# Six tiles of 512 tokens for the second sequence and a mixed row of widths for the third and fourth, in a fused DFT, channel-mix and expert kernel

## The chip, the cores and the metric

One core of one Trainium2 chip runs the whole program. The metric is the time of one execution in device microseconds (us), as a median over several executions. The engines are PE (TensorE; PEld is its loading of stationary operands), DVE (VectorE), ACT (ScalarE), POOL (GpSimd) and SP (SyncE, which issues most DMAs).

## The reference

Three blocks follow each other, over 4 sequences of 3072 tokens with 256 channels. The router at the end sees the tokens in order.

```
X = fft over tokens, then over channels; x = real part           # 4 x 3072 x 256
xk = mu_k * x + (1 - mu_k) * x_prev ; xr likewise with mu_r
k = relu(xk @ w_k)                       # 256 -> 1024
x = sigmoid(xr @ w_r) * (k * k @ w_v)    # 1024 -> 256
x = x.reshape(12288, 256)
expert = argmax(x @ w_gate)              # 8 experts
# each expert takes the first 384 tokens that choose it, in order of the tokens
h = relu(disp @ w1) ; y = h @ w2         # per expert: 384 x 256 -> 1024 -> 256
out[i] = gate_w[i] * y[expert[i], pos[i]] if token i was kept, else 0
```

A token that comes after its expert's 384 rows are full gets a row of zeros, so once all eight experts are full no later token changes the output.

## The kernel before

**Tiles.** The DFT puts one sequence after the other into `xt` (channels on the partitions, tokens along the free axis). The channel mix and the router then walk over tiles of tokens. `TILES`, `WIDTH`, `OFFSET` (L46 to L51) give them: tiles 0 to 5 are the first sequence with 512 tokens each, tiles 6 to 13 the second with 384 each, tiles 14 to 21 the third with 384, and so on. Routing works on groups of 128 tokens (`GROUPS_IN`, `GROUPS_BEFORE`).

**One tile on PE.** In the order of the program: the first two of eight `up` blocks (product with `w_k`, 6 matmuls of the tile's width each, in three terms of a split into high and low parts); between them the routing of the tile before (`route_rows`: transposes L1443 and scores L1453; `route_counts`: L1464 and L1466); 12 matmuls for the gate (`gate_in`); six more `up` blocks, and eight `down` blocks of 6 matmuls (product with `w_v`). That is 48 + 12 + 48 = 108 matmuls whose moving operand is as wide as the tile, by L310, L1492 and, in the first tile of a sequence, L1505 and L1508 (`first_ups`; there the routing follows both blocks).

**DVE and ACT in a tile.** Each of the eight blocks is `relu` on ACT, `squares` on DVE (L1173), `square_high` on ACT (L831) and `low` on DVE (L1168). DVE also mixes the next tile's input (`difference`, `mix`, `low_part`: 2, 4 and 4 instructions), multiplies with the gate (`gate_out`, L1187, 2 instructions, the last thing that PE's routing of the tile waits for), and does the router's choice in some twenty small instructions (`route_choose`, `route_place`, `route_carry`). Each engine has its program written out in order, with semaphores between them.

**The next sequence.** Its DFT is spread over the last five tiles of the sequence in front (`stage_of`: PAIRING, PAIRING2, STEP1, STEP2, STEP3, counted from the end). In the first sequence alone, tiles 2 to 5 also split a quarter each of the first expert's weights (`up0_part`, one 128x512 instruction on ACT and one on DVE).

**The way out.** `walk` goes over all tiles in a fixed order. From tile 6 on (3072 tokens are the least in which eight experts can be full, `may_be_full`), each engine, after the first part of tile n, waits until the router has counted all tokens up to tile n - 1, loads the count of the least filled expert and branches:

```
before(n)
if may_be_full(n):
    eng.wait_ge(routed, n + 2)
    eng.load(fewest, least[0:1, n + 1:n + 2])
    ...
    eng.br_lt(fewest, cap, on_true=f"stay_{name}_{n}", on_false=f"leave_{name}_{n}")
...
after(n)
```

Below 384 it stays and does the rest of the tile; otherwise it leaves for the expert stage, whose work does not depend on the tiles. PE's first work there is a transposition (`turn`, L1683).

Of the kernel before, what the change touches and what calls it, by code (L numbers as in the profile page):

```python
# [18 lines left out]
P = 128  # L19
# [23 lines left out]
TOK = 512  # L43
GRP = TOK // P
NARROW = 3 * P
TILES = [SEQ // TOK] + [SEQ // NARROW] * (BATCH - 1)  # L46
NTILE = sum(TILES)
NTOK = BATCH * SEQ
PLACES = [(b, t) for b in range(BATCH) for t in range(TILES[b])]
WIDTH = [SEQ // TILES[b] for b, t in PLACES]  # L50
OFFSET = [t * (SEQ // TILES[b]) for b, t in PLACES]  # L51
GROUPS_IN = [w // P for w in WIDTH]
GROUPS_BEFORE = [sum(GROUPS_IN[:n]) for n in range(NTILE + 1)]
CHANNELS = list(range(P)) + [P] + list(range(DIM - 1, P, -1))
SPLIT = P + EXPERTS
STRIP = 32
# [47 lines left out]
def build(nc, ins, out, cap):  # L104
# [106 lines left out]

    lb = banks[7]
    row_banks = [banks[6], vb[0]]
    PAIRS = GRP // 2
    counts = lb[:, 2 * SPLIT:2 * SPLIT + (GRP + 1) * EXPERTS]

    second_in = sem("second_in")
# [321 lines left out]
    with ctx:  # L539
        with nc.Block("main") as block:  # L540
# [132 lines left out]
            @block.gpsimd  # L673
            def _(pool):
                nc.gpsimd.memset(warm[:, :], 0.0).then_inc(setup, 1)
                nc.gpsimd.memset(blank[:, 0:ROW - 1], 0.0).then_inc(setup, 1)
                nc.gpsimd.memset(blank[:, ROW - 1:ROW], FAR).then_inc(setup, 1)
                nc.gpsimd.memset(least[:, 0:2], 0).then_inc(routed, 2)
                nc.gpsimd.memset(gate_w[:, :, :], 0.0).then_inc(gate_blank, 1)
                nc.gpsimd.memset(rows[:, :, :], 0.0).then_inc(rows_free, 1)  # L680
                nc.gpsimd.memset(padded[:, :, :], 0.0)
                for i, (h, cols) in enumerate(WK_PIECES):
                    pool.wait_ge(wk_high, i + 1)
                    nc.gpsimd.tensor_tensor(wk[:, 1, h, cols], raw_wk[:, h, cols], wk[:, 0, h, cols].bitcast(fp32), ALU.subtract).then_inc(wk_split, 1)
                pool.wait_ge(wv_in, 16)
                nc.gpsimd.tensor_copy(wv[:, 0, WV_HALVES[1], :], raw_wv[:, WV_HALVES[1], :]).then_inc(wv_high, 1)
                pool.wait_ge(wv_high, len(WV_HALVES))
                for part in WV_QUARTERS:
                    nc.gpsimd.tensor_tensor(wv[:, 1, part, :], raw_wv[:, part, :], wv[:, 0, part, :].bitcast(fp32), ALU.subtract).then_inc(wv_split, 1)
                pool.wait_ge(consts_in, 16 * CONSTS)  # L690
                pool.wait_ge(x_high, len(MIXED))
                nc.gpsimd.tensor_copy(earlier[:, :], small[:, 0:P])
                nc.gpsimd.tensor_copy(ones[:, :], small[:, P:2 * P])
                nc.gpsimd.tensor_copy(token[:, :], token0).then_inc(tables, 1)
                pool.wait_ge(slots_blank, 16)

                def route(m):
                    if m > 0:
                        pool.wait_ge(scattered, 16 * GROUPS_BEFORE[m])
                        pool.sem_inc(rows_free, 1)  # L700
                    pool.wait_ge(row_copied, CREDIT + PAIRS * (m + 1))
                    pool.wait_ge(slots_ready, m + 1)
                    if may_be_full(m):
                        pool.wait_ge(first_rows_in, 16 * needed_at(m))
                    for g in range(GROUPS_IN[m]):
                        nc.gpsimd.indirect_dma_start(  # L706
                            out=slots_dram,
                            out_offset=bass.IndirectOffsetOnAxis(ap=slot[:, g:g + 1], axis=0),
                            in_=rows[:, g, :], in_offset=None,
                            bounds_check=SLOTS - 1, oob_is_err=False,  # L710
                        ).then_inc(scattered, 16)

                def before(n):
                    if n > 0:
                        route(n - 1)

                walk(pool, before, lambda n: None, lambda: route(NTILE - 1), lambda n: pool.sem_inc(waits_held, 1))

                for left in (te_full, act_left, dve_left, sp_left):
                    pool.wait_ge(left, 1)  # L720
                pool.wait_ge(out_zeroed, 16 * ZEROED)
                for e in range(EXPERTS):
                    i = e % 2
                    for j in range(SP):
                        pool.wait_ge(ye_ready, SP + e * SP + j + 1)
                        nc.gpsimd.indirect_dma_start(  # L726
                            out=out, out_offset=bass.IndirectOffsetOnAxis(ap=who[:, i, j:j + 1], axis=0),
                            in_=ye[:, i, j, :], in_offset=None,
                            bounds_check=NTOK - 1, oob_is_err=False,
                        ).then_inc(written[i], 16)  # L730
            @block.scalar
            def _(act):
# [81 lines left out]
                def rows_out(m, k):  # L814
                    if k == 0:
                        act.wait_ge(rows_free, m + 1)
                    act.wait_ge(rows_full, m * PAIRS + k + 1)
                    groups = pair(m, k)
                    into = rows[:, groups, 0:2 * SPLIT].rearrange("p g (h c) -> p g h c", h=DH)[:, :, :, 0:P]
                    held = row_banks[k].rearrange("p (g h c) -> p g h c", g=2, h=DH)[:, 0:groups.stop - groups.start]  # L820
                    nc.scalar.activation(into, held, ACT.Copy).then_inc(row_copied, 1)  # L821

                def route(m):
                    for k in range(PAIRS):
                        rows_out(m, k)

                def square_high(n, f):
# [17 lines left out]
                def before(n):  # L845
                    if opens(n):
                        hidden(n, 0)
                        hidden(n, 1)
                        if n > 0:
                            route(n - 1)  # L850
                    else:
                        rows_out(n - 1, 0)
                        hidden(n, 0)
                        rows_out(n - 1, 1)
                        hidden(n, 1)
                    if n == 0:
                        hidden(n, 2)
                        hidden(n, 3)
                    if opens(n):
                        gates(n)  # L860
# [498 lines left out]
            def _(pe):  # L1359
# [46 lines left out]
                def step3_edge(seq, n):  # L1406

                    pe.wait_ge(ze_ready, len(TRIPLES) * (seq + 1))
                    pe.wait_ge(row_copied, CREDIT + PAIRS * n)
                    last_k = z[:, :, ZO + P]  # L1410
                    for j in range(JS):
                        done = mm(edge_bank[0:N2, j:JOWN:JS], m_even[:, j:SCOLS:JS], last_k, start=True, stop=True)
                    done.then_inc(edge_full, 1)
# [147 lines left out]
                def down(n, f):  # L1561
                    pe.wait_ge(squared, CREDIT + n * FT + f + 1)
                    if f == 0:
                        pe.wait_ge(x3_done, DH * (n + 1))
                        pe.wait_ge(row_copied, CREDIT + PAIRS * n)
                        if n == 0:
                            pe.wait_ge(hb_drained, CREDIT + len(opening_banks))
                            pe.wait_ge(wv_split, len(WV_QUARTERS))
                    for h in range(DH):
                        cut = slice(h * P, (h + 1) * P)  # L1570
                        done = product(pe, vb[h][:, 0:WIDTH[n]], [(wv[:, 0, f, cut], wv[:, 1, f, cut], k2_at(0, n, f), k2_at(1, n, f))],
                                       first=f == 0, last=f == FT - 1)
                        if f == FT - 1:
                            done.then_inc(v_full, 1)
                    if f < FT - 1:
                        done.then_inc(k2_used, 1)
                    else:
                        pe.sem_inc(k2_used, 1)
# [28 lines left out]
                def after(n):  # L1607
# [12 lines left out]
                    if stage == STEP1:  # L1620
                        step1(seq, later_pairs, 0)
                    elif stage == STEP2:
                        step2(seq, later_pairs, 0)
                    elif stage == STEP3:
                        pe.wait_ge(row_copied, CREDIT + PAIRS * n)
                        step3(seq, later_quads, 1)
                    up(n, 5)
                    if stage == STEP3:
# [81 lines left out]
                AHEAD = len(hbe)  # L1710

                def leave(n):
                    pe.wait_ge(row_copied, CREDIT + PAIRS * n)
                    turn(0, 0, 0)
                    pe.wait_ge(act_left, 1)
                    for f in range(AHEAD):
# [56 lines left out]
```

## Time and profile before

| what | value |
|---|---|
| median of 3 runs | 585.71 us (585.43 to 585.9) |
| profiled execution | 584.71 us, of which the profile's span is 582.9 us |
| busy share of the span: PE, PEld, DVE, ACT | 98%, 89%, 77%, 55% |

The profiled execution took 1.8 us more than its span; that part lies outside the trace. Times below are microseconds from the span's start. Matmuls overlap, and the length given for one is longer than the time from one to the next, so the work of PE is read here from the starts of its weight loads, one for each matmul.

### The profile page before, as it was taken

To read this page: it belongs to the slowest core of one execution; us is meant where nothing else is said; L and a number is where in the kernel's file an instruction comes from. 1 tells how busy PE (TensorE), PEld (TensorE's weight loads), DVE (VectorE), ACT (ScalarE), POOL (GpSimd) and SP (SyncE) were. 2 spreads that over 40 slices of the span, in tenths; PEclk is the share of its full clock that TensorE was granted. 3 is DMA by queue.
4 is the path that set the end of the run, shared out by engine and by line. 5 is a ranking of instruction groups with operands and counts; after the bars stand their busy time and mean duration, and the time that the engine had idled before them with its cause. 6 is when DMAs were issued, how large, how long until landed. Compare 5 with 4: busy or idle time off the path is not lost.

```text
span 582.9 us, 10466 instructions
## 1 busy us (share of the span) xinstructions
PE 571.7 (98%) x3528; PEld 517.4 (89%) x3528; DVE 449.8 (77%) x1140; ACT 320.9 (55%) x718; POOL 95.5 (16%) x101
## 2 busy tenths in 40 slices
PE   8999999999999999999999999999999999999996
PEld 4978888888888899999999999999998999999995
DVE  4689898978777689978998877778887677776672
ACT  2675546453645655654565454656648566675561
POOL 1610302020202002220122020202202222012221
PEclk9999999999999999999999999999999999999999
DMA  8419975251510004401111010016205854355000
GB/s 305 165 52 175 337 286 200 73 184 54 186 60 24 3 1 143 167 11 59 35 38 34 3 31 2 4 31 215 66 1 187 337 184 133 130 186 200 28 29 27
DMA packets 42076, 63.89 MB, mean 110 GB/s; under 512 B 4486, under 2 KB 31703, under 8 KB 42012
## 3 DMA queue, kind: packets, MB, share of 16 engines
q1 hardware_dynamic: 38268, 56.59, 30.5%
q0 software_dynamic: 3744, 6.52, 3.2%
q8 instruction: 31, 0.51, 0.4%
q14 instruction: 33, 0.27, 0.2%
HBM read 40.60 MB, written 26.63 MB: 115 GB/s over the span
## 4 chain that ended last, share of the span: by engine, by line
PE 88%; DVE 5%; issue 2%; ACT 2%; SPq 1%; DMA 1%; POOLq 0%; DVEq 0%; ACTq 0%
PE bank L310 55%; PE bank L1736 7%; PE bank L1492 6%; PE bank L1737 4%; PE bank L1391 3%; PE bank L1403 2%; PE bank L1443 2%; PE bank L1376 2%; PE bank L1453 1%; DMA first_partner<-in_x 1%; PE bank L1683 1%; DVE square L1173 1%; DVE xk_raw L1037 1%; DVE xt L1022 1%; ACT k L831 1%
## 5 line engine op out<-in xcount | busy, mean ns | idle before, releaser
L310 PE MATMUL bank<-k,wv 128*128 128x384 f32 (+1 forms) x768 | 159.0, 357 | 0.0
L310 PEld LDWEIGHTS bank<-k,wv 128*128 128x128 f32 x768 | 137.0, 188 | 11.3
L310 PE MATMUL bank<-xk,wk 128*128 128x384 f32 (+1 forms) x564 | 119.6, 357 | 0.0
L706 POOL DMA_INDIRECT dispatched<-rows,slot x54 | 57.8, 1070 | 344.5 <-DVE slot L1144 332.9
L310 PEld LDWEIGHTS bank<-xk,wk 128*128 128x128 f32 x564 | 100.1, 188 | 7.5
L836 ACT ACTIVATE relu<-bank 128x384 f32<-128x384 f32 (+1 forms) x130 | 68.6, 530 | 68.3 <-PE bank L310 52.6
L1173 DVE TENSOR_TENSOR square<-relu 128x384 f32<-128x384 f32 (+1 forms) x129 | 78.3, 609 | 28.2 <-ACT relu L836 23.4
L831 ACT ACTIVATE k<-square 128x384 fp32r<-128x384 f32 (+1 forms) x129 | 72.3, 561 | 17.1 <-DVE square L1173 16.9
L1168 DVE TENSOR_TENSOR k<-square,k 128x384 fp32r<-128x384 f32 (+1 forms) x128 | 77.2, 603 | 3.5 <-ACT k L831 3.5
L1736 PE MATMUL bank<-down_w,he 128*128 128x512 f32 x184 | 65.8, 399 | 0.0
L1337 DVE SCALAR_TENSOR_TENSOR he<-bank,he 128x384 fp32r<-128x384 f32 x64 | 35.7, 557 | 30.3 <-ACT he L956 29.6
L1737 PE MATMUL bank<-down_w,he 128*128 128x256 f32 x184 | 51.6, 281 | 0.0
L956 ACT ACTIVATE he<-bank 128x384 fp32r<-128x384 f32 x64 | 31.5, 492 | 33.6 <-PE bank L310 29.2
L726 POOL DMA_INDIRECT out_rows<-ye,who x24 | 23.3, 973 | 115.2 <-DVE ye L1353 111.3
L1492 PE MATMUL bank<-xk,wk 128*128 128x384 f32 (+1 forms) x168 | 41.5, 371 | 0.0
L1736 PEld LDWEIGHTS bank<-down_w,he 128*128 128x128 f32 x184 | 34.5, 188 | 7.5
L310 PE MATMUL bank<-xr,wr 128*128 128x384 f32 (+1 forms) x186 | 38.3, 354 | 0.0
L821 ACT ACTIVATE rows<-bank 128x512 f32<-128x512 f32 (+1 forms) x32 | 16.8, 530 | 37.8 <-PE bank L1443 37.8
L310 PEld LDWEIGHTS bank<-xr,wr 128*128 128x128 f32 x186 | 33.2, 188 | 2.5
L1737 PEld LDWEIGHTS bank<-down_w,he 128*128 128x128 f32 x184 | 34.8, 189 | 0.0
L812 ACT ACTIVATE xr<-xr_raw 128x384 fp32r<-128x384 f32 (+1 forms) x34 | 19.1, 563 | 24.7 <-DVE xr_raw L1037 24.5
L1492 PEld LDWEIGHTS bank<-xk,wk 128*128 128x128 f32 x168 | 28.7, 188 | 1.7
(160 smaller groups left out, 838.5 us busy)
## 6 DMA issues: line engine op xcount, KB each, us to landing
out_rows<-blank SPq DMA_DIRECT2D x16, 768.0 KB, 4.4
raw_up<-in_moe_w SPq DMA_DIRECT2D x8, 1024.0 KB, 5.3
raw_down<-in_moe_w SPq DMA_DIRECT2D x8, 1024.0 KB, 8.9
got<-dispatched SPq DMA_DIRECT2D x18, 409.5 KB, 3.1
x_area<-in_x SPq DMA_DIRECT2D x12, 384.0 KB, 5.9
y<-in_x SPq DMA_DIRECT2D x9, 384.0 KB, 7.7
dispatched<-blank SPq DMA_DIRECT2D x1, 3276.0 KB, 22.5
first_partner<-in_x SPq DMA_DIRECT2D x3, 384.0 KB, 6.3
```

The lines of the kernel that those rows point to most:

```text
L310: done = nc.tensor.matmul(bank, w, x, start=first and i == 0, stop=last and i == len(terms) - 1)
L706: nc.gpsimd.indirect_dma_start(out=slots_dram, out_offset=bass.IndirectOffsetOnAxis(ap=slot[:, g:g + 1], axis=0), in_=rows[:, g, :], in_of ...
L726: nc.gpsimd.indirect_dma_start(out=out, out_offset=bass.IndirectOffsetOnAxis(ap=who[:, i, j:j + 1], axis=0), in_=ye[:, i, j, :], in_offset ...
L831: nc.scalar.activation(k2_at(0, n, f), square[:, f % 2, 0:WIDTH[n]], ACT.Copy).then_inc(k2_high, 1)
L836: nc.scalar.activation(relu[:, f % 2, 0:WIDTH[n]], up_bank(n, f)[:, 0:WIDTH[n]], ACT.Relu).then_inc(hb_drained, 1)
L956: nc.scalar.activation(he[:, 0, f, :], hbe[f % 3][:, 0:cap], ACT.Relu).then_inc(he_high, 1)
L1168: nc.vector.tensor_tensor(k2_at(1, n, f), square[:, f % 2, 0:WIDTH[n]], k2_at(0, n, f).bitcast(fp32), ALU.subtract).then_inc(squared, 1)
L1173: nc.vector.tensor_tensor(square[:, f % 2, 0:WIDTH[n]], relu[:, f % 2, 0:WIDTH[n]], relu[:, f % 2, 0:WIDTH[n]], ALU.mult).then_inc(square_ ...
L1337: nc.vector.scalar_tensor_tensor(he[:, 1, f, :], hbe[f % 3][:, 0:cap], 0.0, he[:, 0, f, :].bitcast(fp32), ALU.max, ALU.subtract).then_inc( ...
L1492: done = mm(hb[f % 2][:, 0:WIDTH[n]], *terms[k], start=k == 0, stop=k == len(terms) - 1)
L1736: mm(both(ybe[j]), he[:, 0, f, cut], down_w[i][:, :, f, :], start=f == 0, stop=False, skip_group_check=True)
L1737: done = mm(ybe[j][:, DIM:2 * DIM], he[:, 1, f, cut], down_w[i][:, 0, f, :], start=False, stop=f == FT - 1, skip_group_check=True)
```

## The change

The second sequence gets six tiles of 512 tokens in place of eight of 384. The third and fourth get ten tiles each, of 384, 256, 256, 384, 256 tokens, twice. The tables that follow from the widths are computed from a list of widths, and the number of row copies of a tile, so far always two, becomes one for a tile of 256 (`PAIRS_IN`). Nothing else is changed. The tiles of the changed kernel are written with a prime below: 0' to 5' are the first sequence, 6' to 11' the second (512 each), 12' has 384 tokens (up to token 6528), 13' 256 (up to 6784), 14' 256 (up to 7040), 15' 384.

```diff
 NARROW = 3 * P
-TILES = [SEQ // TOK] + [SEQ // NARROW] * (BATCH - 1)
+MIXED_WIDTHS = [NARROW, 2 * P, 2 * P, NARROW, 2 * P] * 2
+WIDTHS = [[TOK] * (SEQ // TOK)] * 2 + [MIXED_WIDTHS] * (BATCH - 2)
+TILES = [len(widths) for widths in WIDTHS]
 NTILE = sum(TILES)
...
-WIDTH = [SEQ // TILES[b] for b, t in PLACES]
-OFFSET = [t * (SEQ // TILES[b]) for b, t in PLACES]
+WIDTH = [WIDTHS[b][t] for b, t in PLACES]
+OFFSET = [sum(WIDTHS[b][:t]) for b, t in PLACES]
...
+PAIRS_IN = [(g + 1) // 2 for g in GROUPS_IN]
+PAIRS_BEFORE = [sum(PAIRS_IN[:n]) for n in range(NTILE + 1)]
...
-                    pool.wait_ge(row_copied, CREDIT + PAIRS * (m + 1))
+                    pool.wait_ge(row_copied, CREDIT + PAIRS_BEFORE[m + 1])
...
-                        rows_out(n - 1, 1)
+                        if PAIRS_IN[n - 1] > 1:
+                            rows_out(n - 1, 1)
```

The same replacement of `PAIRS * n` by `PAIRS_BEFORE[n]` is made on PE and ACT.

What that does to the order is seen on PE. First, tile 15 of before, the second of the third sequence, from its first matmuls to the branch (`xk,wk` are the up blocks, `small,x` the transposes, `x,gate_w` the scores, `padded` the counts, `xr,wr` the gate):

```order
L1492 MATMUL bank<-xk,wk 128x384 x2
L1443 MATMUL bank<-small,x 128x128 x3
L1453 MATMUL bank<-x,gate_w 32x96 x8
L1443 MATMUL bank<-small,x 128x128 x3
L1492 MATMUL bank<-xk,wk 128x384 x8
L1464 MATMUL bank<-padded,ones 128x32 x3
L1466 MATMUL bank<-padded,earlier 128x24
L1492 MATMUL bank<-xk,wk 128x384 x2
L310 MATMUL bank<-xr,wr 128x384 x6
L448 TENSOR_LOAD least
```

The same place of the change, tile 13' (line numbers are 3 or 4 higher there):

```order
L1496 MATMUL bank<-xk,wk 128x256 x2
L1447 MATMUL bank<-small,x 128x128 x3
L1457 MATMUL bank<-x,gate_w 32x96 x8
L1447 MATMUL bank<-small,x 128x128 x3
L1496 MATMUL bank<-xk,wk 128x256 x8
L1468 MATMUL bank<-padded,ones 128x32 x3
L1470 MATMUL bank<-padded,earlier 128x24
L1496 MATMUL bank<-xk,wk 128x256 x2
L313 MATMUL bank<-xr,wr 128x256 x6
L451 TENSOR_LOAD least
```

The up and gate matmuls are 256 wide; the routing between them still has the three groups of the 384 tokens in front.

Second, PE in tile 14', the tile behind that one, from its routing to the branch and, on the way out, the first work of the expert stage (`small,got`):

```order
L1447 MATMUL bank<-small,x 128x128 x2
L1457 MATMUL bank<-x,gate_w 32x64 x8
L1447 MATMUL bank<-small,x 128x128 x2
L1496 MATMUL bank<-xk,wk 128x256 x8
L1468 MATMUL bank<-padded,ones 128x24 x2
L1470 MATMUL bank<-padded,earlier 128x16
L1496 MATMUL bank<-xk,wk 128x256 x2
L313 MATMUL bank<-xr,wr 128x256 x6
L451 TENSOR_LOAD least
L454 COMPARE_AND_BRANCH
L456 BRANCH_PREFETCH_HINT
L1687 MATMUL bank<-small,got 128x128 x6
```

Here the routing too is a group shorter, two in place of three; the number of instructions in the up and gate parts is the same as in any other tile.

## Rows read from the trace of the kernel before

**Rows 1.** The page: busy time and share of engines, and the chain that ended last.

```profile
PE 571.7 (98%) x3528; PEld 517.4 (89%) x3528; DVE 449.8 (77%) x1140; ACT 320.9 (55%) x718; POOL 95.5 (16%) x101
...
PE 88%; DVE 5%; issue 2%; ACT 2%; SPq 1%; DMA 1%; POOLq 0%; DVEq 0%; ACTq 0%
```

**Rows 2.** Groups by form: relu at two widths: count, then busy us and mean ns.

```profile
L836 ACT ACTIVATE relu<-bank 128x384 f32<-128x384 f32 x82 | 40.0, 491 | 39.6 <-PE bank L310 29.4 <-PE bank L1492 5.6 <-PE bank L1508 1.8
L836 ACT ACTIVATE relu<-bank 128x512 f32<-128x512 f32 x48 | 28.6, 597 | 28.7 <-PE bank L310 23.2 <-PE bank L1492 5.1 <-PE bank L1535 0.4
```

**Rows 3.** Timeline of PE: runs of 36 and 24 matmuls: start, us, engine, instruction, count.

```profile
200.11 8.12 PEld L310 LDWEIGHTS bank<-k,wv 128*128 128x128 f32 x36
222.72 6.25 PEld L310 LDWEIGHTS bank<-k,wv 128*128 128x128 f32 x36
...
574.82 3.03 PE L310 MATMUL bank<-down_w,he 128*128 128x256 f32 x24
```

**Rows 4.** Timeline of PE's weight loads: the first of tiles 1 to 7, 10, 11, 14 to 16.

```profile
56.87 0.41 PEld L1492 LDWEIGHTS bank<-xk,wk 128*128 128x128 f32 x2
...
83.24 0.41 PEld L1492 LDWEIGHTS bank<-xk,wk 128*128 128x128 f32 x2
...
109.61 0.41 PEld L1492 LDWEIGHTS bank<-xk,wk 128*128 128x128 f32 x2
...
142.41 0.41 PEld L1492 LDWEIGHTS bank<-xk,wk 128*128 128x128 f32 x2
...
174.73 0.41 PEld L1492 LDWEIGHTS bank<-xk,wk 128*128 128x128 f32 x2
...
208.27 0.76 PEld L1505 LDWEIGHTS bank<-xk,wk 128*128 128x128 f32 x4
...
228.96 0.36 PEld L1492 LDWEIGHTS bank<-xk,wk 128*128 128x128 f32 x2
...
289.76 0.36 PEld L1492 LDWEIGHTS bank<-xk,wk 128*128 128x128 f32 x2
...
310.29 0.36 PEld L1492 LDWEIGHTS bank<-xk,wk 128*128 128x128 f32 x2
...
390.82 0.71 PEld L1505 LDWEIGHTS bank<-xk,wk 128*128 128x128 f32 x4
...
411.46 0.36 PEld L1492 LDWEIGHTS bank<-xk,wk 128*128 128x128 f32 x2
...
431.73 0.36 PEld L1492 LDWEIGHTS bank<-xk,wk 128*128 128x128 f32 x2
```

**Rows 5.** Groups by form on DVE: one instruction at three widths.

```profile
L1173 DVE TENSOR_TENSOR square<-relu 128x384 f32<-128x384 f32 x81 | 45.2, 560 | 10.5 <-ACT relu L836 7.2
L1173 DVE TENSOR_TENSOR square<-relu 128x512 f32<-128x512 f32 x48 | 33.1, 691 | 17.6 <-ACT relu L836 16.2
...
L1316 DVE TENSOR_TENSOR up_low<-raw_up,up_high 128x256 fp32r<-128x256 f32 x24 | 8.3, 417 | 0.0
```

**Rows 6.** Timeline of DVE in tile 8: start, us, instruction, and idle time before it.

```profile
249.07 1.07 DVE L1187 TENSOR_TENSOR x<-gate_r,bank 128x384 f32<-128x384 f32 x2 [1.37 <-PE bank L310]
...
255.17 0.16 DVE L1155 TENSOR_TENSOR next_slot<-next_slot,bank 128x8 f32<-128x8 f32 x1 [0.40 <-issue]
...
267.10 1.14 DVE L1037 SCALAR_TENSOR_TENSOR xr_raw<-xr_raw,mu_r,xt 128x384 f32<-128x384 f32 x2
269.34 1.07 DVE L1187 TENSOR_TENSOR x<-gate_r,bank 128x384 f32<-128x384 f32 x2 [1.10 <-PE bank L310]
```

**Rows 7.** Timeline of tile 16 up to the way out.

```profile
434.96 0.14 PEld L1464 LDWEIGHTS bank<-padded,ones 128*128 128x128 bf16 x3 [0.16 <-DVE padded L1117]
...
435.47 0.16 DVE L1135 TENSOR_REDUCE least<-base 128x1 int32<-128x8 f32 x1
...
436.38 0.75 PEld L1683 LDWEIGHTS bank<-small,got 128*128 128x128 f32 x6
```

**Rows 8.** DMA issues of the page: count, KB each, median us to landing.

```profile
y<-in_x SPq DMA_DIRECT2D x9, 384.0 KB, 7.7
```

More of the change, by code:

```diff
@@ L213, in build @@
     row_banks = [banks[6], vb[0]]
-    PAIRS = GRP // 2
     counts = lb[:, 2 * SPLIT:2 * SPLIT + (GRP + 1) * EXPERTS]
@@ L816, in rows_out @@
                         act.wait_ge(rows_free, m + 1)
-                    act.wait_ge(rows_full, m * PAIRS + k + 1)
+                    act.wait_ge(rows_full, PAIRS_BEFORE[m] + k + 1)
                     groups = pair(m, k)
@@ L823, in route @@
                 def route(m):
-                    for k in range(PAIRS):
+                    for k in range(PAIRS_IN[m]):
                         rows_out(m, k)
@@ L1408, in step3_edge @@
                     pe.wait_ge(ze_ready, len(TRIPLES) * (seq + 1))
-                    pe.wait_ge(row_copied, CREDIT + PAIRS * n)
+                    pe.wait_ge(row_copied, CREDIT + PAIRS_BEFORE[n])
                     last_k = z[:, :, ZO + P]
@@ L1564, in down @@
                         pe.wait_ge(x3_done, DH * (n + 1))
-                        pe.wait_ge(row_copied, CREDIT + PAIRS * n)
+                        pe.wait_ge(row_copied, CREDIT + PAIRS_BEFORE[n])
                         if n == 0:
@@ L1624, in after @@
                     elif stage == STEP3:
-                        pe.wait_ge(row_copied, CREDIT + PAIRS * n)
+                        pe.wait_ge(row_copied, CREDIT + PAIRS_BEFORE[n])
                         step3(seq, later_quads, 1)
@@ L1712, in leave @@
                 def leave(n):
-                    pe.wait_ge(row_copied, CREDIT + PAIRS * n)
+                    pe.wait_ge(row_copied, CREDIT + PAIRS_BEFORE[n])
                     turn(0, 0, 0)
```

## The prediction, made before the changed kernel ran

> **What bounds the kernel now.** I read the page first. PE is busy for 98% of the span, and the chain of work that ended last runs over PE for 88% of it; DVE holds 5% [rows 1]. So a tile costs what PE needs for it, plus the places where DVE comes late. Next, how many tiles ran. The groups by form show 48 relus of 512 columns, six tiles of eight, and 82 of 384 [rows 2]: ten whole tiles and two blocks of an eleventh. The kernel left in tile 16, with 3072 + 10 x 384 = 6912 tokens routed. It had looked at 6528 (in tile 15) and stayed. Then the rate of PE. Thirty-six loads from 200.11 up to the next row at 208.27 give 0.2267 us for a matmul of 512 columns; from 222.72 to 228.96 they give 0.1733 for 384 [rows 3, 4]. The difference is 0.0533 for 128 columns, so a line through both gives 0.120 at 256, and 24 matmuls of that width took 3.03 us, at most 0.126 each with the tail of the last in it [rows 3]. Last, the starts of the tiles [rows 4]. Lengths in the first sequence: tile 1 26.37, tile 2 26.37, tile 3 32.80, tile 4 32.32, tile 5 33.54. With 384: tile 6 20.69, tile 14 20.64, tile 15 20.27, and tile 16 up to the way out 4.65, from 431.73 to 436.38 [rows 4, 7]. The whole second sequence took 390.82 - 208.27 = 182.55 [rows 4].
>
> **The tokens that are left out.** Where between 6528 and 6912 the last expert became full is not in the trace. It follows from the reference and its inputs: the least chosen expert has 373 rows at token 6528, its 384th is token 6705, and it has 387 at 6784, the end of tile 13'. So the changed kernel leaves in tile 14', with 128 tokens fewer, after 14 whole tiles in place of 16.
>
> **A: the second sequence.** Tiles 7' to 11' have the widths and the DFT stages that tiles 1 to 5 have, so I take those lengths: 26.37 + 26.37 + 32.80 + 32.32 + 33.54 = 151.40. Tile 6' has no twin. It stands, as tile 6 does, behind a STEP3 tile of 512 tokens, and routes the same four groups; its 108 wide matmuls are 128 columns wider: 20.69 + 108 x 0.0533 = 26.45. Together 177.85 against 182.55: **4.70 us gained**. The gain is two tiles' routing and their fixed parts; the columns are the same. Two things differ from the first sequence. The tiles from 6' on have the branch, at which DVE paused for 0.40 us in tile 8 [rows 6]; tiles 2 to 5 had the `up0_part`, one instruction of about 0.69 us by the square of the same size [rows 5]. These nearly cancel on DVE, except in 7', for which tile 1 is the model without either. PE shows no price of the branch: tiles 15 and 1 differ by 6.10 us [rows 4], and the columns explain 5.76 of that, with a fourth group to route for the rest. I take nothing. Bounds: below, the stall that a late DVE made in the second sequence, tile 10 with 310.29 - 289.76 = 20.53 against 20.27 [rows 4], six times, 1.6 us; above, 0.5 us, less than the `up0_part` of one tile that tile 11' no longer has in its last stretch.
>
> Loads move too. The DFT input of the third sequence is still fetched by SP in the first tile of the second, but is paired in the second tile (7'), not the fourth. That leaves some 25 us between issue and use where the median landing took 7.7 [rows 8], and the first sequence has the same distance. If that cover failed, each late chunk would hold DVE for what is left of 7.7. I cost it at nothing.
>
> **B: tile 12'.** It has 384 tokens behind a STEP3 tile of 512, as tile 6, so 20.69, where tile 14 took 20.64: **0.05 lost**.
>
> **C: tile 13'.** It takes the place of tile 15 with 20.27. If PE alone set its length, 108 matmuls would save 5.76: 14.5, the lower bound. But ten of these stand in front of `route_counts`, and there PE already waits 0.16 us for DVE's one-hot rows at 384 columns [rows 7]; those ten cannot gain, which gives 15.0. Now DVE. In tile 8 it needed from 249.07 (its `gate_out`) to 267.10 + 1.14 = 268.24 for everything up to the next `gate_out`, and then waited 1.10 for PE [rows 6]. That is 19.17 us. Twenty-six of its instructions in that stretch have the tile's width (8 squares, 8 lows, 2 differences, 4 mixes, 4 low parts). From 512 to 384 one loses 0.131 us, and 417 ns at 256 against 560 say 0.14 [rows 5]; with 0.133 the stretch shrinks by 3.46 to 15.7. So in this tile DVE is no longer ahead of PE, and what is late next is `gate_out`, behind which stand PE's transposes of the routing in 14'. I take 15.5, near the row of DVE, a little less because some of its waits in tile 8 were for PE: **4.77 us gained**. Bounds: 14.5 and 16.2, which is DVE's 15.7 and one more pause of the branch's kind.
>
> VectorE: DVE Perf Modes in the Trainium skill (The TRN2 errata) speaks against this tile: it charges each instruction from SBUF a fixed latency, asks for at least 512 elements to spread it, and gives an fp32 tensor_tensor (N + 151)/0.96 ns. That is 424 ns at 256, and the trace's 417 agrees. Were each such length paid in full, without the overlap that the starts in tile 8 show, an estimate from that page is 26 x 0.424 us and some 5 us for the rest of DVE's instructions, about 16 us; the sum by it would be 0.5 us worse.
>
> **D: the way out.** From the start of tile 16 to PE's first expert work were 4.65 us. In 14' 18 matmuls shrink, 0.96 in all, of which ten again sit in front of the wait; routing has a group fewer. But after the least count (435.47 + 0.16) the branch must be read, and PE had work until 436.38 in the meantime [rows 7]; with shorter gate matmuls it may stand there. I take 4.1, **0.55 gained**; bounds 0 and 1.3 (0.96 and about 0.3 for the group).
>
> **The sum.** 4.70 - 0.05 + 4.77 + 0.55 = 9.97, say 10.0. The expert stage behind it is the same program, 146.5 us from 436.38 to the span's end, and I cost it at nothing. The profiled execution of 584.71 becomes 574.7. The runs' median is 1.00 above that execution, so **575.7 us**.
>
> **Rivals.** First, one that ends slower: 14' is not the last tile. The branch there leaves only if the least filled expert has 384 or more; with 383 the rest of 14' (15.5 in all, in place of 4.1) and the head of 15' (about 4.65) are run: 16.0 us more, 591.7. Three rows of margin (387 to 384) decide it. The run of before, which left at the first look after token 6705, speaks against it. 3 in 100.
>
> Second: DVE sets the pace in the 512 tiles of the second sequence as well. For it speaks that tile 10 lost 0.26 when DVE had more to do; against it that tiles 1 to 5 hold PE with a similar DVE load. Six times the 0.40 pause, 2.4 us, and tile 13' at 16.2, 0.7 more: 578.8. 8 in 100.
>
> Third: the tile count is worth nothing, the second sequence costs the same per token at either width, as it would if the fixed part of a tile were hidden elsewhere. Then A is 0 and the time 580.4. The lengths of tiles 1 and 15 speak against it: 51.5 and 52.8 ns for a token [rows 4]. 3 in 100.
>
> **How the numbers follow.** My forecast has 85 in 100, the rivals 3, 8 and 3, and 1 is left for what I did not think of, on the slow side. With all upper bounds the gain is 5.2 - 0.05 + 5.8 + 1.3 = 12.2, or 573.5; with all lower ones 3.1 - 0.05 + 4.1 + 0 = 7.1, or 578.6. The range is 573.6 to 578.8, which takes in the second rival and leaves out about 1 in 10. This kernel's runs lie within 0.1% of each other, so 0.2% (1.2 us) is about what can be told from no change. Faster by more than that: 0.95; the same: 0.01; slower: 0.04.
>
> **What would show it.** In the changed trace: 96 relus of 512 columns (12 tiles of eight), 8 of 384, and 10 of 256 (one tile and two blocks). Tile 6' should start at 208.3 as tile 6 did, 12' at about 386.1, 13' at 406.8, 14' at 422.3, and PE's first expert work at 426.4. In 13' DVE should wait hardly at all before `gate_out`. A start of 12' after 387.5 would show the second or third rival; 18 or more relus of 256 columns the first. An expert stage that is not 146.5 us long would be a cost that I left out.

## The result, and the profile after

The changed kernel takes 575.49 us (median of 6 runs, 574.81 to 577.14) against 585.81 (6 runs, 585.13 to 587.65): a ratio of 0.9827, 95% interval 0.9806 to 0.9848. The forecast was 575.7. The execution whose profile is shown took 577.14, the longest of the six, for a reason that lies outside the tiles and is looked for below.

Relu of the changed kernel by form, as in [rows 2] (count, busy us, mean ns):

```profile
L839 ACT ACTIVATE relu<-bank 128x512 f32<-128x512 f32 x96 | 57.2, 598 | 62.1 <-PE bank L313 50.6 <-PE bank L1496 10.2 <-PE bank L1512 0.7
...
L839 ACT ACTIVATE relu<-bank 128x384 f32<-128x384 f32 x8 | 3.8, 486 | 4.9 <-PE bank L313 2.5 <-PE bank L1512 2.3
...
L839 ACT ACTIVATE relu<-bank 128x256 f32<-128x256 f32 x10 | 3.8, 377 | 2.4 <-PE bank L313 1.2 <-PE bank L1496 1.2
```

Twelve tiles of 512, one of 384, one of 256 and two blocks of the next: it left in tile 14', after 6784 tokens. The page, as in [rows 1]:

```profile
PE 563.9 (98%) x3275; PEld 484.1 (84%) x3275; DVE 433.2 (75%) x1044; ACT 310.3 (54%) x669; POOL 95.2 (17%) x100
...
PE 93%; DVE 3%; issue 2%; DMA 1%; ACT 1%; SPq 0%; POOLq 0%; DVEq 0%; ACTq 0%
```

PE is still the engine that sets the end, now over 93% of the chain. The starts of the tiles, as in [rows 4] and [rows 7] (timeline of PE's weight loads: start, us, then the wait before in brackets):

```profile
208.16 0.87 PEld L1509 LDWEIGHTS bank<-xk,wk 128*128 128x128 f32 x4
...
234.71 0.41 PEld L1496 LDWEIGHTS bank<-xk,wk 128*128 128x128 f32 x2
...
386.30 0.76 PEld L1509 LDWEIGHTS bank<-xk,wk 128*128 128x128 f32 x4
...
407.00 0.36 PEld L1496 LDWEIGHTS bank<-xk,wk 128*128 128x128 f32 x2
...
411.32 0.77 PEld L313 LDWEIGHTS bank<-xr,wr 128*128 128x128 f32 x6 [0.22 <-issue]
...
422.19 0.31 PEld L1496 LDWEIGHTS bank<-xk,wk 128*128 128x128 f32 x2
...
426.20 0.64 PEld L1687 LDWEIGHTS bank<-small,got 128*128 128x128 f32 x6 [0.27 <-issue]
...
432.90 0.30 PEld L313 LDWEIGHTS bank<-xe,up_high 128*128 128x128 f32 x2 [2.15 <-issue]
```

| stretch | before | forecast | after |
|---|---|---|---|
| second sequence | 182.55 | 177.85 | 178.14 |
| first tile of the third (384) | 20.64 | 20.69 | 20.70 |
| tile 15 (384) or 13' (256) | 20.27 | 15.5 | 15.19 |
| the way out | 4.65 | 4.1 | 4.01 |
| first expert work begins at | 436.38 | 426.41 | 426.20 |
| from there to the span's end | 146.5 | 146.5 | 149.1 |

The tiles gave 10.18 us, 0.2 more than forecast. In this execution 2.6 us of that were lost again behind them: PE stood for 2.15 us before the first of its expert code (the row at 432.90), where before it had stood 0.97. The windows of this stretch (start and end, us, PE busy, PEld busy, DVE, ACT, POOL, the granted clock, DMA share, GB/s) show what followed:

```profile
426.20:432.00 5.80, 4.44 (x24) 3.67 (x24) 2.91 (x10) 4.72 (x12) 1.95 (x2) 1.00 0.08 16
432.00:436.00 4.00, 3.07 (x10) 3.10 (x11) 1.77 (x5) 0.88 (x3) 0.00 (x0) 0.65 0.51 150
436.00:440.00 4.00, 4.00 (x22) 3.98 (x22) 2.73 (x8) 2.40 (x7) 0.00 (x0) 0.93 0.56 217
```

After the pause PE ran at the lower of its clock's two levels, 1.2 in place of 2.4 GHz, for some 3.5 us, then at full speed again until its work was done.

DVE in tile 13', as in [rows 6]:

```profile
406.85 1.07 DVE L1191 TENSOR_TENSOR x<-gate_r,bank 128x384 f32<-128x384 f32 x2 [1.72 <-PE bank L313]
...
421.36 0.87 DVE L1041 SCALAR_TENSOR_TENSOR xr_raw<-xr_raw,mu_r,xt 128x256 f32<-128x256 f32 x2
422.15 0.78 DVE L1191 TENSOR_TENSOR x<-gate_r,bank 128x256 f32<-128x256 f32 x2
```

From one `gate_out` to the next are 15.30 us, and no idle time is left before the second, where tile 8 still had 1.10. PE, for its part, stood 0.22 us at the branch inside the tile (the row at 411.32). Which of the two set the 15.19 us is asked below.

### The profile page after: what moved, and what is told of

Read it like the earlier page. It is cut to its first block, busy times and chain, and to the rows that moved or that the text cites. A ratio compares the mean times of both kernels' runs of the same rounds, so it can differ in the third digit from the quotient of the medians.

```text
span 575.3 us, 9691 instructions
## 1 busy us (share of the span) xinstructions
PE 563.9 (98%) x3275; PEld 484.1 (84%) x3275; DVE 433.2 (75%) x1044; ACT 310.3 (54%) x669; POOL 95.2 (17%) x100
## 3 DMA queue, kind: packets, MB, share of 16 engines
q0 software_dynamic: 3696, 6.52, 3.2%
## 4 chain that ended last, share of the span: by engine, by line
PE 93%; DVE 3%; issue 2%; DMA 1%; ACT 1%; SPq 0%; POOLq 0%; DVEq 0%; ACTq 0%
PE bank L313 59%; PE bank L1740 7%; PE bank L1496 5%; PE bank L1741 4%; PE bank L1395 3%; PE bank L1380 3%; PE bank L1407 3%; PE bank L1447 2%; PE bank L1457 1%; DMA first_partner<-in_x 1%; PE bank L1687 1%; PE bank L1509 1%; DVE xt L1026 1%; PE bank L1700 0%; PE bank L1697 0%
## 5 line engine op out<-in xcount | busy, mean ns | idle before, releaser
L313 PE MATMUL bank<-k,wv 128*128 128x512 f32 (+2 forms) x672 | 154.5, 380 | 0.0
L313 PE MATMUL bank<-xk,wk 128*128 128x512 f32 (+2 forms) x492 | 116.1, 382 | 0.0
L839 ACT ACTIVATE relu<-bank 128x512 f32<-128x512 f32 (+2 forms) x114 | 64.7, 571 | 69.4 <-PE bank L313 54.4
L313 PEld LDWEIGHTS bank<-xk,wk 128*128 128x128 f32 x492 | 88.4, 188 | 15.6
L1177 DVE TENSOR_TENSOR square<-relu 128x512 f32<-128x512 f32 (+2 forms) x113 | 74.3, 660 | 32.8 <-ACT relu L839 29.3
L834 ACT ACTIVATE k<-square 128x512 fp32r<-128x512 f32 (+2 forms) x113 | 68.1, 602 | 14.7 <-DVE square L1177 14.2
L1172 DVE TENSOR_TENSOR k<-square,k 128x512 fp32r<-128x512 f32 (+2 forms) x112 | 73.6, 657 | 2.9 <-ACT k L834 2.9
L1496 PE MATMUL bank<-xk,wk 128*128 128x512 f32 (+1 forms) x144 | 38.3, 389 | 0.0
L313 PE MATMUL bank<-xr,wr 128*128 128x512 f32 (+2 forms) x162 | 37.1, 376 | 0.0
L824 ACT ACTIVATE rows<-bank 128x512 f32<-128x512 f32 (+1 forms) x27 | 15.7, 591 | 38.3 <-PE bank L1447 38.3
L313 PE MATMUL bank<-xe,up_high 128*128 128x384 f32 x112 | 29.7, 347 | 1.9 <-DVE he L1341 1.9
```

Source lines behind the costliest of these rows:

```text
L313: done = nc.tensor.matmul(bank, w, x, start=first and i == 0, stop=last and i == len(terms) - 1)
L834: nc.scalar.activation(k2_at(0, n, f), square[:, f % 2, 0:WIDTH[n]], ACT.Copy).then_inc(k2_high, 1)
L839: nc.scalar.activation(relu[:, f % 2, 0:WIDTH[n]], up_bank(n, f)[:, 0:WIDTH[n]], ACT.Relu).then_inc(hb_drained, 1)
L1172: nc.vector.tensor_tensor(k2_at(1, n, f), square[:, f % 2, 0:WIDTH[n]], k2_at(0, n, f).bitcast(fp32), ALU.subtract).then_inc(squared, 1)
L1177: nc.vector.tensor_tensor(square[:, f % 2, 0:WIDTH[n]], relu[:, f % 2, 0:WIDTH[n]], relu[:, f % 2, 0:WIDTH[n]], ALU.mult).then_inc(square_ ...
L1496: done = mm(hb[f % 2][:, 0:WIDTH[n]], *terms[k], start=k == 0, stop=k == len(terms) - 1)
```

## The experiments

All are edits of the changed kernel. Tile lengths come from the profile of each, as in the table above. The runs were made in three groups, each beside the kernel before, whose median was 585.53 us in the first (the halves, the late look, 384-256-128), 585.80 in the second (512-128, the pause) and 584.78 in the third (the narrow tile first).

**The two halves.** The second sequence alone, and the mixed row alone:

```diff
-WIDTHS = [[TOK] * (SEQ // TOK)] * 2 + [MIXED_WIDTHS] * (BATCH - 2)
+WIDTHS = [[TOK] * (SEQ // TOK)] * 2 + [[NARROW] * (SEQ // NARROW)] * (BATCH - 2)
```

```diff
-WIDTHS = [[TOK] * (SEQ // TOK)] * 2 + [MIXED_WIDTHS] * (BATCH - 2)
+WIDTHS = [[TOK] * (SEQ // TOK)] + [[NARROW] * (SEQ // NARROW)] + [MIXED_WIDTHS] * (BATCH - 2)
```

> One half of the change alone: six tiles of 512 for the second sequence, the third and fourth in eights of 384 as before. It leaves after 6912 tokens, as before, so no token is saved. Theory (PE sets the pace, two tiles' routing and fixed parts are saved): the second sequence takes 178.1 us as in the changed kernel, and the time is 585.8 - 4.5 = 581.3. Rival (DVE's pause at the branch eats the gain of wider tiles): 583.5 or more. Rival (the width is worth nothing): 585.8.

> The other half alone: eight tiles of 384 for the second sequence, the mixed row for the third and fourth. Theory: it leaves after 6784 tokens, gains 5.1 us on the tile of 256 and 0.6 on the way out: 580.1. Rival (the width is worth nothing, all of the gain is the 128 tokens and two fewer looks): 575.8. Rival (the halves help each other, so that neither alone gives its part): above 581.

Measured: 581.03 us (ratio 0.9918, 0.9899 to 0.9938) and 580.39 (0.9916, 0.9895 to 0.9937), beside 585.53 for the kernel before. That is 4.5 and 5.1 us, 9.6 together, where the whole change gave 10.3 in its own comparison: the halves add up, with 0.7 us left over, less than the spread of the runs. Weight loads of the first:

```profile
208.19 0.87 PEld L1509 LDWEIGHTS bank<-xk,wk 128*128 128x128 f32 x4
...
386.07 0.76 PEld L1509 LDWEIGHTS bank<-xk,wk 128*128 128x128 f32 x4
...
406.76 0.36 PEld L1496 LDWEIGHTS bank<-xk,wk 128*128 128x128 f32 x2
...
427.03 0.36 PEld L1496 LDWEIGHTS bank<-xk,wk 128*128 128x128 f32 x2
...
431.69 0.75 PEld L1687 LDWEIGHTS bank<-small,got 128*128 128x128 f32 x6
```

The second sequence takes 177.88, forecast 177.85, and the two tiles of 384 behind it 20.69 and 20.27, as before. Of the second:

```profile
411.73 0.36 PEld L1496 LDWEIGHTS bank<-xk,wk 128*128 128x128 f32 x2
...
426.97 0.31 PEld L1496 LDWEIGHTS bank<-xk,wk 128*128 128x128 f32 x2
...
430.98 0.64 PEld L1687 LDWEIGHTS bank<-small,got 128*128 128x128 f32 x6 [0.28 <-issue]
```

Its tile of 256 takes 15.24 and its way out 4.01, as in the whole change. The rival of a width that is worth nothing falls with both.

**The look at the least count.** The first look after 6144 tokens, so the six tiles of the second sequence have none:

```diff
-        return GROUPS_BEFORE[n] * P >= SLOTS
+        return GROUPS_BEFORE[n] * P >= 2 * SEQ
```

> The changed kernel with the first look at the least count in the thirteenth tile (after 6144 tokens) in place of the seventh: six looks and branches on every engine are gone, and nothing else. Theory (the branch costs PE nothing in a tile of 512): 575.5, within 0.3, and tiles of the second sequence as long as before to 0.1 us. Rival (DVE's pause of 0.4 us at each branch is paid): 573.1. If PE itself stands at the branch for 0.2 us as in the tile of 256: 574.3.

Measured: 574.75 us (0.9813, 0.9793 to 0.9832), an interval that overlaps that of the changed kernel. Its weight loads:

```profile
208.06 0.87 PEld L1509 LDWEIGHTS bank<-xk,wk 128*128 128x128 f32 x4
...
386.16 0.76 PEld L1509 LDWEIGHTS bank<-xk,wk 128*128 128x128 f32 x4
```

178.10 against 178.14: six looks cost PE nothing in tiles of 512, and the rival that has DVE's pause paid there falls. The median is 0.75 us below the 575.5 that was expected within 0.3, so the number missed; but the first expert work begins at 426.18 in this profile and at 426.20 in the one above, so what the medians differ by is not in the tiles.

**Who sets the pace of the tile of 256.** The tile behind it becomes 128 wide, which takes 128 columns off eight of DVE's instructions in it (those that prepare the next tile):

```diff
-MIXED_WIDTHS = [NARROW, 2 * P, 2 * P, NARROW, 2 * P] * 2
+MIXED_WIDTHS = [NARROW, 2 * P, P] * 4
```

> The third and fourth sequence in tiles of 384, 256, 128, four times: the kernel leaves after the same 6784 tokens, but from the beginning of a tile of 128, not 256. Theory (PE sets the pace of the tile of 256, with DVE just in time): that tile stays at 15.2 us, the way out shrinks by 0.3 to 0.5 us of its 4.0, and the time is 575.1. Rival (DVE sets the pace of the tile of 256): eight of its instructions there are 128 columns narrower, 1.06 us, so the tile falls to about 14.8 and the time is 574.7. Rival (a tile of 128 cannot load its weights as fast, so the way out does not shrink): 575.5.

Measured: 574.88 us (0.9816, 0.9796 to 0.9837). DVE at the end of the tile of 256, then PE's starts of that tile and the next:

```profile
421.35 0.61 DVE L1041 SCALAR_TENSOR_TENSOR xr_raw<-xr_raw,mu_r,xt 128x128 f32<-128x128 f32 x2
422.94 0.78 DVE L1191 TENSOR_TENSOR x<-gate_r,bank 128x256 f32<-128x256 f32 x2 [0.98 <-PE bank L313]
```

```profile
407.78 0.36 PEld L1496 LDWEIGHTS bank<-xk,wk 128*128 128x128 f32 x2
...
422.98 0.31 PEld L1496 LDWEIGHTS bank<-xk,wk 128*128 128x128 f32 x2
```

DVE now waits 0.98 us for PE, and the tile still takes 15.20. So PE set the pace and DVE was just in time; the rival by DVE falls. The way out, which the theory had 0.3 to 0.5 us shorter, did not shrink (3.99 against 4.01): there the other rival held.

**The other side of that edge.** The narrow tile first, so that it prepares one of 384:

```diff
-MIXED_WIDTHS = [NARROW, 2 * P, 2 * P, NARROW, 2 * P] * 2
+MIXED_WIDTHS = [2 * P, NARROW, P] * 4
```

> The third and fourth sequence in tiles of 256, 384, 128, four times: again 6784 tokens before the way out, but the narrow tile first. Theory (a tile of 256 costs more than its columns only where a routed tile with more groups and the branch stand in its head on PE; as the first tile of a sequence it has twelve gate matmuls to cover both): the tile of 256 takes 20.70 - 5.76 = 14.9, that of 384 some 20.0 with a group fewer to route, 34.9 against 35.9, and the way out stays at 4.0: 574.4. Rival (DVE is late behind the third step of the DFT and a narrow first tile cannot hide it): 15.5 or more for the first tile and no gain, 575.4.

A miss: 575.80 us (0.9839, 0.9823 to 0.9856). PE's weight loads:

```profile
386.01 0.65 PEld L1509 LDWEIGHTS bank<-xk,wk 128*128 128x128 f32 x4
...
402.16 0.30 PEld L1496 LDWEIGHTS bank<-xk,wk 128*128 128x128 f32 x2
403.55 0.20 PEld L1447 LDWEIGHTS bank<-small,x 128*128 128x128 f32 x2 [1.09 <-DVE x L1191]
...
423.02 0.36 PEld L1496 LDWEIGHTS bank<-xk,wk 128*128 128x128 f32 x2
```

The tile of 256 takes 16.15, not 14.9, and PE then waits 1.09 us for `gate_out`: 37.01 for the two tiles in place of 35.89. DVE at the end of the tile:

```profile
402.03 1.14 DVE L1041 SCALAR_TENSOR_TENSOR xr_raw<-xr_raw,mu_r,xt 128x384 f32<-128x384 f32 x2
403.09 0.74 DVE L1191 TENSOR_TENSOR x<-gate_r,bank 128x256 f32<-128x256 f32 x2
```

The rival's forecast of no gain holds, but not its reason: DVE did not come late out of the third step, since before the `gate_out` at 385.76 it had waited 1.23 us for PE. It fell behind inside the tile, and no idle time is left before the `gate_out` at 403.09. Eight instructions 128 columns wider are 8 x 0.133 = 1.06 us on DVE, about what PE waits; the same eight made narrower had left DVE waiting 0.98. This tile differs from 13' in more than that: it is the first of its sequence, routes four groups, and PE waits in it for ACT and DVE besides (0.33 and 0.41 us). So the two runs suggest that the tile of the change stands on the edge between them; how much of the miss comes from the eight instructions is not shown.

**Narrower still.** 512 and 128 in place of 384 and 256:

```diff
-MIXED_WIDTHS = [NARROW, 2 * P, 2 * P, NARROW, 2 * P] * 2
+MIXED_WIDTHS = [TOK, P, 2 * P, 2 * P, NARROW] * 2
```

> The third and fourth sequence begin with tiles of 512 and 128 tokens, then 256: the same 6784 tokens and the same number of tiles before the way out, cut 512 + 128 in place of 384 + 256. The two took 20.70 + 15.19 = 35.89 us. Theory that a tile costs its columns (0.0533 us less a matmul for each 128 columns) plus a fixed part: 26.5 for the 512, and 15.2 - 5.8 = 9.4 for the 128: 35.9 and no change. Rival, DVE sets the pace below 256 columns: its 26 instructions shrink by 3.5 us from 15.2, so 11.7, 38.2 in all and 2.3 us slower. Rival, a matmul cannot be issued faster than its weights load (some 0.11 us from one load to the next for the narrowest operands seen): 3.1 + 98 x 0.11 = 13.9, 40.4 in all and 4.5 us slower.

Measured: 579.96 us (0.9900, 0.9884 to 0.9916). Its weight loads, and DVE at the end of the tile of 128:

```profile
413.31 0.41 PEld L1496 LDWEIGHTS bank<-xk,wk 128*128 128x128 f32 x2
...
424.05 4.10 PEld L313 LDWEIGHTS bank<-k,wv 128*128 128x128 f32 x36
428.07 0.30 PEld L1496 LDWEIGHTS bank<-xk,wk 128*128 128x128 f32 x2
```

```profile
428.00 0.63 DVE L1191 TENSOR_TENSOR x<-gate_r,bank 128x128 f32<-128x128 f32 x2 [0.85 <-PE bank L313]
```

The tile of 128 takes 14.76, only 0.43 less than one of 256. Thirty-six matmuls from 424.05 to 428.07 are 0.112 us each, where the line through 512 and 384 would have 0.067: below 256 columns the spacing hardly falls. DVE waits 0.85 us for PE, so the rival by DVE falls. The third theory, a floor of the weight loads, comes nearest (13.9 expected; the head with four groups took 3.37 in place of 3.1, the stop at the branch 0.26). The rows show the floor; that the weight loads make it is argued.

**The pause before the expert code.** Five matmuls more behind the last ones of the way out; the prefetch hint for the expert code at the start of the last tiles (on top of the late look); and the changed kernel again:

```diff
                     for f in range(AHEAD):
                         expert_up(0, 0, f)
+                    for _ in range(5):
+                        nc.tensor.matmul(banks[6][:, 0:cap], up_w[0][0][:, 0, 0:P], xe[:, 0, 0, 0, :], start=True, stop=True)
```

```diff
+            if may_be_full(n):
+                far = eng.mark_branch_hint_location()
             before(n)
...
-                    far = eng.mark_branch_hint_location()
                     leave(n)
```

> The changed kernel with five more matmuls of 384 columns on PE (0.87 us) behind the three products of the way out; their result is never read. In the profiled execution PE stood 2.15 us there before the expert code, and then ran at half rate for some 3.5 us. Theory (PE waits for the code of the expert stage, and the clock falls when the pause has been long): the pause shrinks to about 1.3 us with the same end, no clock below 0.998 in any run, the runs that were 2 us above the others vanish, and the median is 575.0. Rival (the pause is a wait for data or for DVE, so the matmuls are simply added): 576.4. Rival (the half rate has nothing to do with the pause): the slow third of the runs stays.

> The kernel with the late look (574.75 us), and in it the prefetch hint for the expert code at the start of the last tiles rather than on the way out, some 4 us earlier. Theory (PE's pause of 2.2 us before the expert code is the fetch of that code, which the hint starts): the pause falls to about the 1.0 us that DVE's first result takes anyway, no run shows a clock of 0.995, median 573.7. Rival (the pause is not a fetch, or the hint does not start it): pause 2.2 us, 574.75. Rival (an early hint pushes out code that is needed when the kernel stays): a new gap in the tiles of 384 and 256, slower than 574.75.

> The changed kernel itself once more, beside the others on one chip. Theory: 575.5 within 0.4, tile starts within 0.2 us of the first profile, a pause of 1 to 2.3 us before the expert code, and about one run in three 2 us above the others with a clock near 0.995. If the pause belongs to where the code lies, it is again 2.1 us here; if it varies from run to run, another length.

Measured: 575.51 (0.9832, 0.9818 to 0.9845), 578.43 (0.9874, 0.9858 to 0.9889) and 575.31 us (0.9826, 0.9813 to 0.9840). PE's row behind the pause with the five matmuls:

```profile
432.79 0.30 PEld L313 LDWEIGHTS bank<-xe,up_high 128*128 128x128 f32 x2 [1.11 <-issue]
```

It resumes 6.52 us after its first expert work (426.27). Without the matmuls it was 6.70 in the first profile of the changed kernel, but 5.33 in the second, which follows below. So by these rows alone the matmuls may have filled a long pause, or have been added to a short one. For the first speak the median, which is 0.20 us above that of the changed kernel beside it and not 0.87, and the instruction packets looked at in the next section; it is likely, not shown. The time gained nothing. No run of it had a clock under 0.997, but neither had any of the five runs of the changed kernel beside it one under 0.998, so what the cover does for the clock stays open. The executions 2 us above the others, which were expected in one of three of the changed kernel, did not come here. The changed kernel again:

```profile
426.47 0.64 PEld L1687 LDWEIGHTS bank<-small,got 128*128 128x128 f32 x6 [0.43 <-issue]
...
431.80 0.30 PEld L313 LDWEIGHTS bank<-xe,up_high 128*128 128x128 f32 x2 [0.91 <-issue]
```

The same program, and now 0.91 us of pause and 146.1 to the end of the span. So the pause varies between executions of one program and is not a property of the change. The hint:

```profile
411.48 0.10 PEld L1469 LDWEIGHTS bank<-padded,ones 128*128 128x128 bf16 x1 [0.87 <-issue]
...
425.44 0.19 PEld L313 LDWEIGHTS bank<-k,wv 128*128 128x128 f32 x1 [1.66 <-issue]
...
436.00 0.30 PEld L313 LDWEIGHTS bank<-xe,up_high 128*128 128x128 f32 x2 [0.99 <-issue]
```

With it PE stopped twice in the tile of 256, in the middle of runs of like matmuls, for 0.87 and 1.66 us with nothing that the profile shows it waiting for. The tile took 18.29 us in place of 15.19. Behind the second stop PE ran at the lower level of its clock (granted clock 0.50 from 426.90 to 430.30), and the way out took 4.79 in place of 4.01. The third theory held in its number: an early hint costs more than it saves. Whether it pushes out code, as the theory has it, the rows do not show. The 0.99 before the expert code can't be put down to it, since the run above had 0.91 without.

The last run joined the narrow first tile and the late look:

> The same with the first look after 6144 tokens, as in the run with the late look. Theory (tiles of 512 pay nothing for the look): the same tile lengths as the run beside it to 0.1 us, 574.4 within 0.4. Rival (each look costs, as the 0.6 us between the medians of the late look and of the changed kernel would have it): 573.8.

Measured: 577.26 us (0.9860, 0.9842 to 0.9878), the other way than both theories. Its tiles are nearly as long as beside it (16.41 and 20.91 against 16.15 and 20.86, the way out 4.38 in both), so the first missed its 0.1 by a little. But its profile has a pause of 2.16 and 149.0 us from the first expert work to the end, the other 1.06 and 146.4. Of the 3.1 us between the two profiles 2.6 are this. The median of this kernel is 1.5 us higher than without the late look, and that of the late look above 0.7 lower than without: differences of this size between these kernels are not the tiles'.

## Why the prediction was right

**The tokens.** As worked out: the way out is in 14', 6784 tokens, and the rival of a later exit did not come. That the kernel before left at 6912, which the prediction held against this rival, could not speak against it: an expert full at 6912 need not be full at 6784.

**A**, forecast 4.70, is 4.41 in the profile (182.55 - 178.14). Of the 0.29 that it came out smaller, 0.10 is tile 6' (26.55 in place of 26.45), and 0.09 is found in the first sequence of the same execution too, whose tiles 1 to 5 took 151.49 in place of 151.40. In the half alone the second sequence takes 177.88, the forecast to 0.03. That neither DVE's pause nor PE pays for the look is shown by the late look; that the gain is the two tiles less and not the tokens, by the half alone.

**B**, forecast -0.05, is -0.06.

**C**, forecast 4.77, is 5.08, a size 0.3 too small. The step that mis-sized it is the choice of 15.5 near DVE's row. DVE's stretch, worked out as 15.7, was 15.38 (406.85 to 421.36 + 0.87), in part because a wait for a relu that tile 8 had (0.46) is gone, and PE set the pace at 15.19. That is close to PE's own 15.0 and the 0.22 at the branch, which the forecast had at nothing. So it was right that DVE is no longer ahead of PE, but the number was taken from the wrong engine: DVE was just in time, not late, as the run with 128 columns less for it shows. It came out near because the two rows are near each other. (The upper bound of 16.2 is 16.1 by its own terms, 15.7 and 0.40; nothing hangs on it.)

**D**, forecast 0.55, is 0.64, with the stop of PE behind the branch that the forecast allowed for (0.27, the row at 426.20).

**The sum.** The tiles gave 10.18 in place of 9.97. It is that near partly by luck, as A came out 0.29 below and C 0.31 above.

**The expert stage** was forecast at 146.5 in every case. That is the term that fails in the profile shown, where it took 149.1, and for the sum it was luck that the median does not show it: the medians differ by 10.32, about what the tiles gave. A likely reason, not shown, as only profiled executions have a trace, is that the runs of the kernel before have the same pauses. The profile from which the forecast was made was one with a short pause (0.97), and the 1.00 us between that execution and the median of before, carried over, covered the usual pause in both. That the runs lie within 0.1% of each other was read from three; the six of the kernel before span 2.5 us, or 0.4%.

What makes the pause is not settled. It comes where PE jumps to the expert stage, and moving the prefetch hint produced pauses of the same kind elsewhere; that fits a fetch of instructions. Runtime: NRT & Kernel Launch in the Trainium skill (Instruction fetch mechanics) says that a taken branch outside the code at hand forces such a fetch before execution goes on. The trace agrees as far as it goes. Its list of DMA queues has two for instructions, q8 with packets of some 16 KB and q14 with 8 KB. In the first profile of the changed kernel 21 of their packets moved from 200 to 426 us, and 11 from 427 to 434.

The first packet of q8 behind PE's first expert work also goes with the length of the pause. In the three profiles with a pause of 0.91 to 1.06 us and no early hint it began 0.7 to 2.4 us after that work. In all seven with 1.83 us or more it was 3.4 to 3.7 us, and in the one with the five matmuls 3.6. Which engine a queue serves the trace does not say, so that PE waits for such a packet is argued, not shown.

## What to carry to other kernels

Where work stops at a point that the data decide, choose the cuts so that one falls just behind that point; the gain is the columns not computed, and it holds for these inputs only. A narrow tile is worth its columns only while the engine that prepares the next tile still keeps up: here it did with a tile of the same or a smaller width behind the narrow one, and did not where a wider one followed. Before narrowing further, look whether matmul spacing still follows the columns.

## What was not expected of the hardware

**A floor under narrow matmuls.** From one matmul to the next, each with its own weight load, are 0.227 us at 512 columns, 0.173 at 384, 0.120 at 256 (36 of them in tile 13', from 417.87 to 422.19), and 0.112 at 128.

**The entry to the expert stage.** PE's pause there, and what remained of the span behind the first expert work, in the twelve profiles:

| kernel | pause, us | rest of the span, us |
|---|---|---|
| before | 0.97 | 146.5 |
| changed, first and second profile | 2.15, 0.91 | 149.1, 146.1 |
| second sequence alone | 1.83 | 147.4 |
| mixed row alone | 2.26 | 147.6 |
| late look | 2.17 | 149.1 |
| 384, 256, 128 | 1.95 | 147.2 |
| 512, 128 | 2.05 | 147.4 |
| five matmuls more | 1.11 | 147.3 |
| early hint | 0.99 | 146.3 |
| 256, 384, 128 | 1.06 | 146.4 |
| 256, 384, 128, late look | 2.16 | 149.0 |

The rest takes 146.1 to 146.5 with a pause of about 1 us and 147.2 to 147.6 with a long one; the five matmuls have 147.3 behind a pause of 1.11. In three profiles, after pauses of 2.15 to 2.17 us, PE also ran at 1.2 GHz for some 3.5 us, and the rest took 1.4 to 1.9 us more; after 2.26 and 2.05 it did not. With the early hint the clock fell ahead of the entry, behind the stop of 1.66 us. So the length of a pause does not tell whether the clock falls. It is this, and not the tiles, that makes the two profiles of the changed kernel differ by 2.7 us; that it spreads the other executions of both kernels too is likely, but they have no trace.
